# Turning the experts' result with VectorE squares and on-chip transfers in place of TensorE transposes

### What does this kernel compute?

```python
x = attention(q, k, v, p)                 # 2304 x 512
p = domain_probs / (domain_probs.sum(-1, keepdims=True) + 1e-09)
out = 0
for e in range(4):
    h = np.maximum(x @ w1[e], 0.0)        # 512 -> 1024
    out += p[:, e:e + 1] * (h @ w2[e])    # 1024 -> 512
h = out @ w_in                            # 512 -> 2048
g = h - np.tanh(h)
return g @ w_out                          # 2048 -> 512
```

### Which lines change?

VectorE transposes each of the sixteen 32x32 squares of a 128x128 piece within its place (for all four pieces of a block in one instruction) into the buffer `turned`, in SBUF. SyncE then issues 16 transfers for the block, SBUF to SBUF, each of 32 partitions by 128 columns (16 KB), which carry the squares to their partitions in the low half of `x_turned`. ScalarE rounds from there to the high half, and VectorE subtracts in place. The layout of a tile in `x_turned` goes from features-piece by token to runs of 32 tokens for each of the four pieces in turn, and the wide up matmuls read it so, in runs of 32 columns. The four transposes and their waits are gone from TensorE. There is one buffer `turned`, so a block's turn waits for the moves of the block before. Where VectorE has turns, the first is made early (after the first piece of a batch, after the second slice of a tile), the others behind the last piece or slice and ahead of the sums of the tile.

```diff
+RUN = 32
+MOVES = (P // RUN) ** 2
...
+        turned = sb("turned", "hidden", (2 * SLICES + 4) * hb, [P, D])
...
-            start, j = x_part(tile, width, low, 0), i - first_block(tile)
-            return x_turned[:, start:start + KD * width].rearrange("p (c t) -> p c t", c=KD)[:, :, j * P:(j + 1) * P]
+            start = x_part(tile, width, low) + (i - first_block(tile)) * D
+            return x_turned[:, start:start + D]
...
+            def move_block(i):
+
+                sp.wait_ge(m_turned, i + 1)
+                sp.wait_ge(up_done, ups_before(MOE_GROUPS - 1, last_batch_under(i) + 1))
+                to = x_block(i, 1).bitcast(F32)
+                for s in range(P // RUN):
+                    for r in range(P // RUN):
+                        sp.dma_start(to[s * RUN:(s + 1) * RUN, r * P:(r + 1) * P],
+                                     turned[r * RUN:(r + 1) * RUN, s * P:(s + 1) * P]).then_inc(m_moved, 16)
...
-            def turn_block(i):
...
-                for c in range(KD):
-                    mm = nc.tensor.transpose(bank[:, turn_bank(i), c * P:(c + 1) * P],
-                                             acc[:, i, c * P:(c + 1) * P], ident[:])
-                mm.then_inc(m_turned, 1)
...
-                        else:
-                            pe.wait_ge(m_split, PAIRS)
...
-                to = bank[:, WIDE_H_BANK[f], 0:width]
+                to = bank[:, WIDE_H_BANK[f], 0:width].rearrange("p (n a) -> p n a", a=RUN)
+                x_hi, x_lo = (x_turned[:, bass.ds(x_part(tile, width, low), KD * width)].rearrange(
+                    "p (n c a) -> p n c a", c=KD, a=RUN) for low in range(2))
...
-                act.wait_ge(m_turned, i + 1)
-                nc.scalar.activation(x_block(i, 0), bank[:, turn_bank(i), :].rearrange("p (c t) -> p c t", c=KD),
-                                     ACT.Copy).then_inc(m_hi, 1)
+                act.wait_ge(m_moved, 16 * MOVES * (i + 1))
+                nc.scalar.activation(x_block(i, 0), x_block(i, 1).bitcast(F32), ACT.Copy).then_inc(m_hi, 1)
...
+            def turn_block(i):
+                dve.wait_ge(block_added, blocks_before(MOE_GROUPS - 1, 0) + i + 1)
+                if i >= 1:
+                    dve.wait_ge(m_moved, 16 * MOVES * i)
+                nc.vector.transpose(turned[:].rearrange("p (s c a) -> p s c a", s=P // RUN, c=KD),
+                                    acc[:, i, :].rearrange("p (c s e) -> p s c e", c=KD, s=P // RUN)).then_inc(m_turned, 1)
...
+            def turn_on(blocks):
+
+                for i in blocks[1:]:
+                    block_low(i - 1)
+                    turn_block(i)
...
+                    turns = early_turns(group, b)
                     for n in range(BATCH_UPS):
                         piece_low(group, b, n)
+                        if turns and n == 0:
+                            turn_block(turns[0])
                     for of_group, of_batch in weight_products(group, b):
                         product_low(of_group, of_batch, WP_LATER_BANKS)
-                    for i in early_turns(group, b):
-                        block_low(i)
+                    if turns:
+                        turn_on(turns)
+                        block_low(turns[-1])
...
                     ffn_slice(step, ffn_step, width, f)
-                    if turning and f == 1:
-                        for i in turns_of(tile):
-                            block_low(i)
+                    if turning and f == 1 and turns_of(tile):
+                        turn_block(turns_of(tile)[0])
                 g_low(step, width, SLICES - 1)
                 if tile < SLICES and group + 1 < GROUPS:
                     weight_row_low(group + 1, tile)
+                if turning:
+                    turn_on(turns_of(tile))
+                    dve.wait_ge(m_turned, first_block(tile + 1))
                 add_tile_ffn(group, tile, width // P)
+                if turning and turns_of(tile):
+                    block_low(turns_of(tile)[-1])
```

More of the change, by code:

```diff
@@ L301, in build_program @@
         m_turned = sem("m_turned")
+        m_moved = sem("m_moved")
         m_hi = sem("m_hi")
@@ L323, in blocks_before, with x_part @@
             return group * ALL_BLOCKS + batch // 2 * PAIR_BLOCKS + batch % 2 * MAIN_BLOCKS
-        def x_part(tile, width, low, kd):
-            return first_block(tile) * P * 2 * KD + (low * KD + kd) * width
+        def x_part(tile, width, low):
+            return first_block(tile) * P * 2 * KD + low * KD * width
         def x_block(i, low):
@@ L334, in x_block, with last_batch_under @@
                 width = REST
-            start, j = x_part(tile, width, low, 0), i - first_block(tile)
-            return x_turned[:, start:start + KD * width].rearrange("p (c t) -> p c t", c=KD)[:, :, j * P:(j + 1) * P]
+            start = x_part(tile, width, low) + (i - first_block(tile)) * D
+            return x_turned[:, start:start + D]
+        def last_batch_under(i):
+            return min(i // WIDE_BLOCKS, BATCH - 1)
         def turns_of(tile):
@@ L341, in turns_of @@
             return range(start, start + FFN_TURNS[tile]) if tile < len(FFN_TURNS) else range(0)
[L343 to L347, removed]
         def h_bank(n):
@@ L416, in load_row, with moves_before @@
                 sp.dma_start(stage[slot][:], weights[group, row]).then_inc(row_loaded[slot], 16)
+            def move_block(i):
[6 more added lines that the diff above has]
+                                     turned[r * RUN:(r + 1) * RUN, s * P:(s + 1) * P]).then_inc(m_moved, 16)
+            def moves_before(n):
+                if n == 0:
+                    return range(EARLY_TURNS + 1)
+                if n < len(FFN_TURNS):
+                    return range(turns_of(n - 1)[1], turns_of(n)[1])
+                return range(turns_of(n - 1)[1], ALL_BLOCKS) if n == len(FFN_TURNS) else range(0)
             sp.dma_start(p_raw[:, 0:PAIRS], p_t[:, 0:PAIRS]).then_inc(p_loaded, 16)
@@ L442, in _ @@
                     load_down(group, i)
[L443 to L446, removed]
+            for n in range((GROUPS - MOE_GROUPS) * SLICES):
+                group, row = MOE_GROUPS + n // SLICES, n % SLICES
+                if n >= SLICES + STAGES:
+                    for i in moves_before(n - SLICES - STAGES):
+                        move_block(i)
+                sp.wait_ge(row_split, group * SLICES + row - 1)
+                load_row(group, row, row % STAGES)
             for t in range(WIDE_TILES):
@@ L682, in _ @@
                 first_down(step)
-            def turn_block(i):
[L685 to L690, removed]
-                for c in range(KD):
-                    mm = nc.tensor.transpose(bank[:, turn_bank(i), c * P:(c + 1) * P],
-                                             acc[:, i, c * P:(c + 1) * P], ident[:])
-                mm.then_inc(m_turned, 1)
             def expert_tile(group, par, b):
                 ups, blocks = ups_before(group, b), blocks_before(group, b)
-                products, turns = weight_products(group, b), early_turns(group, b)
+                products = weight_products(group, b)
                 pe.wait_ge(wp_split, KEY_TILES * (product_index(group, b) + 1))
@@ L716, in expert_tile @@
                         pe.wait_ge(up_loaded, (formed[0] + 1) * 16)
[L717 to L720, removed]
                     pe.wait_ge(h_split, ups + 2 * f + 2)
[L722 to L725, removed]
-                        else:
-                            pe.wait_ge(m_split, PAIRS)
+                    if b % 2 == 1 and f == 0 and weight_products(group, b - 1):
+                        of_group, of_batch = weight_products(group, b - 1)[-1]
+                        pe.wait_ge(wp_split, KEY_TILES * (product_index(of_group, of_batch) + 1))
                     for at_bank, column in batch_blocks(b):
@@ L744, in up_wide @@
                     w_lo = up_lo[par][:, kd, f * P:(f + 1) * P]
-                    t_hi = x_turned[:, bass.ds(x_part(tile, width, 0, kd), width)]
-                    t_lo = x_turned[:, bass.ds(x_part(tile, width, 1, kd), width)]
+                    t_hi, t_lo = x_hi[:, :, kd, :], x_lo[:, :, kd, :]
                     nc.tensor.matmul(to, w_hi, t_hi, start=(kd == 0), stop=False)
@@ L765, in ffn_tile @@
                 first = turning and tile == 0
-                turns = turns_of(tile) if turning else range(0)
                 if turning:
@@ L775, in ffn_tile @@
                     up_wide(group % 2, tile, width, f)
[L776 to L782, removed]
+                    if first and f == 1:
+                        pe.wait_ge(block_added, MOE_GROUPS * ALL_BLOCKS)
                 for f in range(SLICES):
@@ L785, in ffn_tile @@
                     for j in range(width // P):
[L786 to L790, removed]
+                        if f == 0 and not first:
+                            pe.wait_ge(block_added, ffn_freed(group, tile, j))
                         down_wide(group % 2, f, j)
```

(16 more changed lines are left out.)

### Where does the old version spend its time?

The page is one execution under the profiler, slowest core; times in us unless marked ns, Lnnn a source line. Parts: engine busy times, 40 slices in busy tenths (PEclk is TensorE's granted clock), DMA queues, the critical chain, the costliest instruction groups (busy, mean ns, idle before and its releaser), DMA issues.

```text
span 1096.4 us, 15738 instructions
## 1 busy us (share of the span) xinstructions
PE 1081.8 (99%) x6373; PEld 901.8 (82%) x6373; DVE 642.4 (59%) x1215; ACT 389.9 (36%) x821; POOL 1.6 (0%) x7
## 2 busy tenths in 40 slices
PE   7899999999999999999999999999999999999998
PEld 5677888887978888888888888888888888898887
DVE  6877343453444445345354364677867868777676
ACT  3344432131222222223122133444535545454353
POOL 0000000000000000000000000000000000000000
PEclk9999999999999999999999999999999999999999
DMA  9531111010020020020010020000000000000111
GB/s 357 195 132 40 39 39 39 1 45 34 2 76 3 1 77 1 2 77 1 1 39 1 1 77 1 1 24 35 20 20 19 19 20 20 19 1 1 63 52 58
DMA packets 16022, 45.33 MB, mean 41 GB/s; under 512 B 1232, under 2 KB 1488, under 8 KB 14544
## 3 DMA queue, kind: packets, MB, share of 16 engines
q1 hardware_dynamic: 15952, 44.34, 11.4%
HBM read 39.62 MB, written 4.72 MB: 40 GB/s over the span
## 4 chain that ended last, share of the span: by engine, by line
PE 96%; DVE 2%; DMA 2%; issue 0%; ACT 0%; SPq 0%; DVEq 0%; ACTq 0%
PE bank L644 12%; PE bank L646 12%; PE bank L645 12%; PE bank L630 6%; PE bank L632 6%; PE bank L631 6%; PE bank L747 6%; PE bank L748 6%; PE bank L749 6%; PE bank L756 6%; PE bank L757 6%; PE bank L758 6%; PE bank L568 3%; DMA kT<-k_t 2%; PE bank L692 1%; PE bank L484 1%
## 5 line engine op out<-in xcount | busy, mean ns | idle before, releaser
L932 ACT ACTIVATE part_hi<-bank 128x288 fp32r<-128x288 f32 (+1 forms) x280 | 95.3, 361 | 296.7 <-PE bank L632 296.6
L644 PE MATMUL bank<-down_hi,part_hi 128*128 128x512 f32 x504 | 200.3, 397 | 0.0
L646 PE MATMUL bank<-down_hi,part_lo 128*128 128x512 f32 x504 | 196.6, 390 | 0.0
L645 PE MATMUL bank<-down_lo,part_hi 128*128 128x512 f32 x504 | 196.2, 389 | 0.0
L1222 DVE SCALAR_TENSOR_TENSOR acc<-bank,pn,acc 128x512 f32<-128x512 f32 x126 | 87.5, 750 | 115.0 <-PE bank L646 115.0
L1211 DVE SCALAR_TENSOR_TENSOR part_lo<-bank,part_hi 128x288 fp32r<-128x288 f32 (+1 forms) x280 | 106.1, 396 | 81.4 <-ACT part_hi L932 81.3
L630 PE MATMUL bank<-a_hi,wp_hi 128*128 128x288 f32 (+2 forms) x512 | 152.6, 298 | 1.2 <-DVE a_lo L1088 1.2
L632 PE MATMUL bank<-a_hi,wp_lo 128*128 128x288 f32 (+2 forms) x512 | 151.9, 297 | 0.0
L631 PE MATMUL bank<-a_lo,wp_hi 128*128 128x288 f32 (+2 forms) x512 | 151.7, 296 | 0.0
L644 PEld LDWEIGHTS bank<-down_hi,part_hi 128*128 128x128 f32 x504 | 94.6, 188 | 39.3 <-issue 21.8
L747 PE MATMUL bank<-x_turned,up_hi 128*128 (+2 forms) x320 | 117.8, 368 | 0.0
(11 more groups left out here) (94 smaller groups left out, 1383.7 us busy)
## 6 DMA issues: line engine op xcount, KB each, us to landing
stage<-weights SPq DMA_DIRECT2D x32, 512.0 KB, 3.8
raw_up<-weights SPq DMA_DIRECT2D x8, 1024.0 KB, 5.0
qT<-q_t SPq DMA_DIRECT2D x4, 1152.0 KB, 6.9
vS<-v_s SPq DMA_DIRECT2D x4, 1024.0 KB, 6.1
kT<-k_t SPq DMA_DIRECT2D x3, 1152.0 KB, 7.5
out<-acc SPq DMA_DIRECT2D x3, 1024.0 KB, 4.3
out<-acc SPq DMA_DIRECT2D x6, 256.0 KB, 2.1
kT<-k_t SPq DMA_DIRECT2D x2, 576.0 KB, 4.3
```

The costliest lines, as they stand in the source:

```text
L644: nc.tensor.matmul(to, s_hi, w_hi, start=(f == 0), stop=False)
L645: nc.tensor.matmul(to, s_hi, w_lo, start=False, stop=False)
L646: mm = nc.tensor.matmul(to, s_lo, w_hi, start=False, stop=(f == SLICES - 1))
```

### How fast was the old version?

| | |
|---|---|
| time, median of 3 (lowest to highest) | 1098.25 us (1098.02 to 1098.36) |
| profiled execution: its own time, its span | 1098.19 us, 1096.4 us |
| TensorE matmul busy | 1081.8 us, 99% of the span |
| TensorE weight load busy (overlaps the matmuls) | 901.8 us, 82% |
| VectorE busy | 642.4 us, 59% |
| ScalarE busy | 389.9 us, 36% |
| granted TensorE clock | 0.9 or more of full speed in all 40 slices of the span |
| chain that ended last | TensorE 96%, VectorE 2%, DMA 2% |

### What was expected?

TensorE was taken to bound the kernel; a block chain of some 10.3 us would leave it dry, adding 49, 30, 20 and 20 us, together 119 with TensorE's 8 us gain included, so 1217 us (1172 to 1250).

### Faster or slower?

Slower: a run takes 16.4% more time than it did.

The changed kernel takes 1278.52 us (median of 4 runs, 1277.6 to 1279.12) against 1098.16 us: 1.1637 times the time before, 95% interval 1.1623 to 1.1651, 180.4 us more. The profiled execution's span is 1276.4 us, and the mean granted TensorE clock over it 0.932 of full speed.

A forecast was written before the change was run, and what follows sets the result against it.

The forecast's parts named there:

- a chain of blocks that VectorE stands in and TensorE waits for: One buffer chains the blocks; VectorE stands in order there, expert sums and next tile's halves behind it, so TensorE runs dry.
- the sum: Over the batches and the first three feed-forward tiles: 119 us added, TensorE's 8 us gain already in it.
- The gain on TensorE: Transposes gone from TensorE: four take about 0.45 us, and all 18 blocks give back 8 us.
- The price of an issue: On the one queue, two issues lie 0.37 us apart, nearly whatever their size, so a block's 16 take 5.9 us.
- The move: Moving one block through the queue: 5.9 us of issues and 2.1 us to land, 8.0 us.
- The landing from the last issue on: At the end of a block's move: a small transfer lands 2.1 us after its issue.
- The turn, the rounding and the split: Other steps of a block's chain: turn 0.7 us (an estimate), rounding on ScalarE 0.65, split 0.7.
- the block's 10.3: One block's chain: turn 0.7, move 8.0, rounding 0.65, split 0.7, handovers 0.2, some 10.3 us.
- That the first block of each set runs behind other work: In each set of blocks, only the first block's chain is hidden behind other work.
- That reading 32-column runs costs nothing: In the wide matmuls: the 32-column pieces that they now read were taken at no cost.
- The lower clock: Idle stretches of 15 us could lower TensorE's clock, full in every slice before, and add some us.
- the forecast of 49, 30, 20 and 20 us: Delay by stage: feed-forward part starts about 49 us late, its first tile adds 30, two further tiles 20 each.

### Why was the prediction wrong?

The forecast was 1217 us (1172 to 1250); the kernel took 1278.5 us. That it is slower, and by a chain of blocks that VectorE stands in and TensorE waits for, was right. The size was not, and the step that failed is the cost of an issue: 0.37 us in the forecast, 0.63 us in the run. With a block's chain as it was measured, the sum becomes 1255 us, outside the range.

The main cause of the measured outcome is that 16 small transfers for each block are issued one behind the other on one queue, inside a chain that nothing covers: an issue starts 0.63 us after the one before, and a block takes 13.22 us. With the same 16 transfers issued half by SyncE and half by ScalarE a block took 8.49 us and the kernel 1221.4 us. Three further kernels leave the squares on their partitions, so their turn is incomplete, but they move the same bytes or none: with 4 transfers a block took 5.75 us and the kernel 1159.4 us, with one 4.29 us and 1140.3 us, with none 2.2 us and 1118.3 us. Of the 180 us, 119 thus go with the twelve issues beyond four, 19 with the three beyond the first, and 22 with the one transfer that is left. The remaining 20 us are the order on VectorE and the new layout, less the transposes. The times with two issuing engines, with 4 transfers and with one are of a single run each. The chain also rests on there being one buffer `turned`; no kernel with a second one was run.

- The gain on TensorE. Four transposes were put at 0.45 us and all at 8. This held: without transfers the feed-forward part began 3.9 us earlier than in the kernel that had only the new layout, for eight blocks.
- The price of an issue. It was taken as 0.37 us from two loads of the kernel before that stood 0.37 us apart, "nearly whatever their size". The first of the two was an issue after a pause, and the second, right behind it, took 0.47 us. Back to back, the moves' issues take 0.59 us and stand 0.63 us apart. The trace before had a warning: 512 KB weight loads issued by themselves show 0.33 us, but the first nine issues of the program stand 0.45 to 0.72 us apart. The pause is not the whole difference, as a move issued alone took 0.46 us; what else makes a move's issue longer stays open. The move was put at 8.0 us and takes 11.2 (696.56 to 707.77). Size indeed played no part: 32 rows 0.59 us, 128 rows 0.60.
- The landing from the last issue on: 2.1 us forecast, from stores of 256 KB; 1.8 measured for the 16 KB moves. The turn, the rounding and the split were put at 0.7, 0.65 and 0.7 us, and took 0.70, 0.63 and 0.69, the split overlapping the next turn by a little. So 3.2 us more in the move, less 0.3 us in the other steps, make 13.2 us out of the block's 10.3. Thirteen such steps lay exposed in the sum, which adds 38 us: 1255 us.
- That the first block of each set runs behind other work. The sixteen issues outlast it: VectorE waits 8.4 and 5.4 us in the batches and 3.2, 3.0 and 3.2 us in the tiles for the first block. The tiles' 9.3 us were not in the sum.
- That reading 32-column runs costs nothing. It costs 6.8 us, as the kernel with the layout alone showed, and eats nearly all that the transposes gave back.
- The lower clock, named as "some us" but not summed. In the stretches between 700 and 936 us the mean granted clock is 0.66 to 0.73 instead of 1.00. At the start of the first tile, after TensorE had waited 34 us, up matmuls stand 0.43 us apart until 771 and then 0.24, 2.2 us for the lot. Five such starts (batch 3 and the first four tiles) cost some 10 us, an estimate from that one. The Trainium skill, TensorE: Matmul & The Clock Gate, "What's actually happening", has just two levels, 1.2 GHz after idling and 2.4 GHz after work. The trace agrees: the pace changes from 0.43 to 0.24 us without a step between, and the granted clock is 0.50 in the idle stretch from 700 to 712 us and 1.00 from 960 us on.

Together 38, 9.3, 6.8 and some 10 us make 64, against a miss of 61. That they meet so closely is in part luck: the clock's share is an estimate, and the batches' waits for first blocks are in no term. By stage the forecast of 49, 30, 20 and 20 us stands against 72.2 us up to the first tile and 42.3, 28.9 and 28.9 us in the three tiles with turns, and of nothing behind them against 2.7 us in the fourth tile and 5.0 us after it. In the three tiles the longer steps and the first blocks make 8.8 + 3.2, 5.8 + 3.0 and 5.8 + 3.2 us and leave next to nothing of the miss (the slow start, the layout and the missing transposes nearly cancel there: in the first tile the weight row is done 22.3 us after the tile's start, 21.7 before); up to the first tile the six longer steps make 17.5 of 23.2 us, and 5.7 are left, where VectorE waits 8.4 and 5.4 us for first blocks.

The clock in the rows of the changed kernel, TensorE's timeline at the start of the first tile:

```profile
766.25 0.80 PE L754 MATMUL bank<-x_turned,up_hi 128*128 128x512 f32 x1 [34.26 <-DVE x_turned L1207]
...
770.26 0.63 PE L754 MATMUL bank<-x_turned,up_hi 128*128 128x512 f32 x1
770.69 0.59 PE L755 MATMUL bank<-x_turned,up_hi 128*128 128x512 f32 x1
771.11 0.40 PE L756 MATMUL bank<-x_turned,up_lo 128*128 128x512 f32 x1
771.35 0.40 PE L754 MATMUL bank<-x_turned,up_hi 128*128 128x512 f32 x1
```

From the second row on, each start is 0.42 or 0.43 us after the one before up to 771.11, and 0.24 us after it from there.

The order on VectorE, which the forecast had in its chain, has a price even without transfers: the kernel with none took 1118.3 us where layout and transposes alone give 1098.3 + 6.8 - 8, about 1097 us. In its trace TensorE waits 6.5, 4.7 and 4.3 us ahead of the second, third and fourth tile, 15.5 in all, and the slow starts behind these waits cost another 6 us, an estimate from the distances of the up matmuls. So the 21 us come from turning the last three sets behind the last slice of a tile rather than in its middle, and from splitting the last block behind the sums. That cause is read from the trace; no kernel with the split moved was run.

### What carries over to other kernels?

Price many small transfers by the issue, at the pace of issues back to back and not by one read after a pause, and multiply it by the length of the chain that they stand in: here the issues, 0.63 us apart, cost 9.4 of a block's 13.2 us, while a single transfer of the same bytes, which leaves the squares on their partitions, landed 2.3 us after its issue. Work moved off the busiest engine is a gain only if its answer comes back before that engine runs out of other work. TensorE gave away 8 us of transposes and waited 171 us for their replacement. A new layout for the sake of a cheaper write is also a new way of reading for every matmul behind it.

### What did the runs show of the hardware?

- An issue on SyncE's queue took 0.33 us for single weight loads of 512 KB, 0.46 to 0.51 us for the only or first one of a block's moves, and 0.59 to 0.60 us for those right behind another, with 0.04 us between them, whether 32 or 128 rows of 512 bytes. ScalarE's issues took 0.61 us in the median, beside SyncE's, whose own stayed at 0.59. Why an issue right behind another costs more was not found out.
- A matmul of 512 float32 columns read in runs of 32 with three such runs skipped between costs about 10 ns more than one that reads them in a row (tiles 22.3 instead of 21.8 us apart, 48 such matmuls in a tile). At 384 columns the tiles differ by 0.1 us or less. The reason is open.
- In the kernel without transfers TensorE came back from waits of 6.5 and 4.7 us at the lower clock (granted clock 0.50 from 719.0 to 722.8 us, behind the first; 0.43 us between up matmuls of 512 columns instead of 0.24), and from one of 4.3 us as well (0.32 us instead of 0.18 at 384 columns).
- VectorE's transpose of a 128x512 block in 32x32 squares took 0.70 us, the same as a subtraction of that size (0.69).
